# Gate logits of the second expert layer: rows through DRAM and VectorE's transpose, gate weights stationary in column groups

## What was changed

The rows `ys` of the unit before are written to a DRAM buffer, read back in 32-row blocks, and transposed by VectorE, like the rows of the next unit. TensorE no longer transposes them. Gate weights are the stationary operand, 32 columns (8 used) for each of four parts of the 512 features, each part in its own column group of the array, and the 256 transposed rows move; the four partial results lie in four groups of 32 partitions of one PSUM bank. ScalarE copies them to SBUF, and a product with a 0/1 matrix adds the four parts and puts the rows back on the partitions. Places in the program move too: on TensorE the two steps go from the first product into the second one, on VectorE the logits are taken after the next unit's rows are split, and one xT_lo part comes ahead of the eviction. The rows of the last unit still take the old way.

```diff
+                def write_y(u):
+                    wait_alone(sp, s_yb, u * (NQ * 16) - (NQ * 16 - 1))
+                    sp.dma_start(y_rows.rearrange("(t p) d -> p t d", p=P), ys[:, :, 0:DM]).then_inc(s_ywrite, 16)
+                def read_y(u):
+                    wait_alone(sp, s_ywrite, u * 16)
+                    for q in range(NQ):
+                        sp.dma_start(yb[q * Q:(q + 1) * Q, :, :],
+                                     y_rows[:, q * P:(q + 1) * P].rearrange("(a t) d -> t a d", t=Q)).then_inc(s_yb, 16)
...
                     wait_alone(sp, s_xsfree[l], u)
+                    if l == 0:
+                        write_y(u)
                     load_blocks(row + j * (2 * P), w, l)
+                    if l == 0:
+                        read_y(u)
...
+                def part_copy(u):
+                    act.wait_ge(s_part, u)
+                    a.activation(part_sb[:, :], ps_part, ACT.Copy).then_inc(s_partsb, 1)
...
ScalarE, unit:
-                    if routes(l, u):
-                        yT_copy(u, 0)
...
-                    if routes(l, u):
-                        yT_copy(u, 1)
...
-                    if routes(l, u):
-                        route_exp(u)
                     split_next(w, l, par, pair, j, 2)
                     xT_hi_part(u + 1, 0)
                     xT_hi_part(u + 1, 1)
+                    if routes(l, u):
+                        part_copy(u)
+                        route_exp(u)
                     split_next(w, l, par, pair, j, 3)
...
+                def y_T(u, t):
+                    if t == 0:
+                        dve.wait_ge(s_yb, u * (NQ * 16) + (NQ * 16 + 1))
+                    half = slice(t * NQ, (t + 1) * NQ)
+                    v_.transpose(yb_t[:, half, :].rearrange("p a d -> p (a d)"),
+                                 yb[:, half, :].rearrange("p a d -> p (a d)")).then_inc(s_ybT, 1)
...
VectorE, unit:
                     hT_lo_part(u, 2, w)
-                    if routes(l, u):
-                        take_logits(u)
-                        choose_next(u)
                     split_next(w, l, par, pair, j, 1)
                     hT_lo_part(u, 3, w)
+                    if routes(l, u):
+                        y_T(u, 0)
+                        y_T(u, 1)
                     rows_T(u + 1, 0)
                     rows_T(u + 1, 1)
                     split_next(w, l, par, pair, j, 2)
                     xT_lo_part(u + 1, 0)
+                    xT_lo_part(u + 1, 1)
+                    if routes(l, u):
+                        take_logits(u)
+                        choose_next(u)
+                    evict(u, 0, w)
                     if routes(l, u):
                         route_b_next(u)
-                    evict(u, 0, w)
-                    xT_lo_part(u + 1, 1)
                     split_next(w, l, par, pair, j, 3)
                     evict(u, 1, w)
...
+                def next_parts(u):
+                    pe.wait_ge(s_ybT, u * 2)
+                    blocks = yb_t[:, :, :]
+                    for k in range(KT):
+                        last = t_.matmul(ps_part[k * Q:(k + 1) * Q, :].rearrange("p (a c) -> p a c", c=Q), wg2_blocks[:, k, :],
+                                         blocks[:, :, k * Q:(k + 1) * Q], start=True, stop=True)
+                    last.then_inc(s_part, 1)
...
                 def next_logits(u):
-                    pe.wait_ge(s_yTsb, u * 2)
+                    pe.wait_ge(s_partsb, u)
+                    for t in range(2):
+                        last = t_.matmul(ps_L[:, t, :], part_sb[:, t * P:(t + 1) * P], add_parts, start=True, stop=True)
+                    last.then_inc(s_L, 1)
...
TensorE, unit:
-                    first_product(u, 0, w, par)
+                    for q in range(FT // 2):
+                        first_product(u, q, w, par)
+                    second_product(u, 0, w, par, range(0, FT // 2))
                     if routes(l, u):
-                        next_T(u, 0)
-                    first_product(u, 1, w, par)
-                    if routes(l, u):
-                        next_T(u, 1)
-                    first_product(u, 2, w, par)
+                        next_parts(u)
+                    second_product(u, 0, w, par, range(FT // 2, 3 * FT // 4))
                     if routes(l, u):
                         next_logits(u)
-                    first_product(u, 3, w, par)
-                    second_product(u, 0, w, par, range(0, FT // 2))
+                    second_product(u, 0, w, par, range(3 * FT // 4, FT))
+                    second_product(u, 1, w, par, range(0, FT // 2))
                     if routes(l, u):
                         next_ranks(u)
-                    second_product(u, 0, w, par, range(FT // 2, FT))
-                    if w == 2:
-                        second_product(u, 1, w, par, range(0, FT))
+                    second_product(u, 1, w, par, range(FT // 2, FT))
```

More of the change, by code:

```diff
@@ L67, in build_program @@
     assert FEAT == P and 2 * D == P and TOK % P == 0 and H % 4 == 0 and E % 2 == 0 and 2 * REST == P
+    y_rows = nc.dram_tensor("y_rows", [2 * P, DM], F32, kind="Internal").ap()
     routed = [nc.dram_tensor(f"routed{l}", [E * CAP, ROW], F32, kind="Internal").ap() for l in range(2)]
@@ L77, in sem @@
             return ctx.enter_context(nc.semaphore(name))
-        consts = sb("consts", [P, 3 * FEAT + KT * 2 * GW + KT * E])
+        consts = sb("consts", [P, 3 * FEAT + KT * 2 * GW + KT * E + KT * Q + E])
         w_sb = consts[:, 0:3 * FEAT].rearrange("p (w f) -> p w f", f=FEAT)
@@ L83, in build_program @@
         wg2 = consts[:, 3 * FEAT + KT * 2 * GW:3 * FEAT + KT * 2 * GW + KT * E].rearrange("p (k e) -> p k e", e=E)
+        after = 3 * FEAT + KT * 2 * GW + KT * E
+        wg2_blocks = consts[:, after:after + KT * Q].rearrange("p (k e) -> p k e", e=Q)
+        add_parts = consts[:, after + KT * Q:after + KT * Q + E]
         w_phi_hi, w_phi_lo = [sb(f"w_phi_{n}", [P, 3, FEAT], F32R) for n in ("hi", "lo")]
@@ L135, in build_program @@
         ys_out = sb("ys_out", [P, 2, ROW])
-        yT = sb("yT", [P, 2, KT, P])
+        yb = sb("yb", [P, 2 * NQ, DM // NQ])
+        yb_t = sb("yb_t", [P, 2 * NQ, DM // NQ])
+        yT = yb_t[:, :, :].rearrange("p (t k) c -> p t k c", t=2)
+        part_sb = sb("part_sb", [P, 2 * P])
         id_i = sb("id_i", [P, 2], I32)
@@ L210, in build_program @@
         ps_YT = bank(6)
+        ps_part = bank(0, 2 * P)
         ps_L = bank(7, 2 * E).rearrange("p (t e) -> p t e", e=E)
@@ L275, in build_program @@
         s_nobody = sem("s_nobody")
+        s_ywrite = sem("s_ywrite")
+        s_yb = sem("s_yb")
+        s_ybT = sem("s_ybT")
+        s_part = sem("s_part")
+        s_partsb = sem("s_partsb")
         s_yT = sem("s_yT")
@@ L409, in _ @@
                 sp.wait_ge(s_gate[l], 2)
+                if l == 0:
+                    sp.sem_inc(s_yb, 1)
                 def other_fills(par, pair, u0, l=l):
@@ L447, in _ @@
                 sp.wait_ge(s_xsfree[l], n)
+                if l == 0:
+                    write_y(n)
                 load_blocks(0, 2, l)
+                if l == 0:
+                    read_y(n)
                 wait_alone(sp, s_xs[l], (n + 1) * (XS_DMAS * 16))
@@ L658, in route_exp, with yT_copy @@
                     a.activation(expd[:, 0:2, :], shifted[:, 0:2, :], ACT.Exp).then_inc(s_expd2, 1)
-                def yT_copy(u, t):
-                    act.wait_ge(s_yT, u * 2 + (t - 1))
+                def yT_copy(t):
+                    act.wait_ge(s_yT, t + 1)
                     a.activation(yT[:, t, :, :].rearrange("p k t -> p (k t)"), ps_YT, ACT.Copy).then_inc(s_yTsb, 1)
+                def part_copy(u):
+                    act.wait_ge(s_part, u)
+                    a.activation(part_sb[:, :], ps_part, ACT.Copy).then_inc(s_partsb, 1)
                 def send_copy(u):
+                    act.wait_ge(s_ys[0], u * 2)
                     act.wait_ge(s_sent2, u * 32 - 16)
@@ L679, in single @@
                     relu(u, 0)
-                    if l == 0:
-                        yT_copy(u, 0)
                     hT_hi_half(u, 0)
-                    if l == 0:
-                        yT_copy(u, 1)
                     relu(u, 1)
@@ L721, in _ @@
                     n = all_units(act, l)
-                    yT_copy(n, 0)
-                    yT_copy(n, 1)
+                    yT_copy(0)
+                    yT_copy(1)
                     send_copy(n)
@@ L1019, in evict @@
                         dve.wait_ge(s_xsfree[l], u + 1)
+                        if l == 0:
+                            dve.wait_ge(s_ywrite, u * 16 + 16)
                         if isinstance(u, int):
@@ L1055, in single @@
                     if l == 0:
-                        route_b_next(u)
+                        take_logits(u)
+                        choose_next(u)
                     evict(u, 0, 1)
@@ L1060, in single @@
                     take_meta(u + 1)
+                    if l == 0:
```

(44 more changed lines are left out.)

## The computation

```python
def _moe2_ref(x, w_gate, w1, w2):
    logits = x @ w_gate                      # [4608, 8]
    expert_idx = np.argmax(logits, axis=1)
    probs = np.exp(logits - logits.max(-1, keepdims=True))
    probs /= probs.sum(-1, keepdims=True) + 1e-09
    gate_w = probs[np.arange(N), expert_idx]
    for e in range(E):
        mask = expert_idx == e
        h = np.maximum(x[mask] @ w1[e], 0.0)
        out[mask] = gate_w[mask, None] * (h @ w2[e])
```

## Baseline

| what | before |
|---|---|
| median of 3 runs (lowest to highest) | 1484.47 us (1483.07 to 1485.65) |
| the profiled execution's own time; its span | 1486.69 us; 1485.0 us |
| TensorE matmul busy | 1436.9 us (97%) |
| VectorE busy | 830.8 us (56%) |
| ScalarE busy | 540.4 us (36%) |
| share of TensorE in the chain that ended last | 92% |
| TensorE busy from 520 to 1000 us, first expert layer | 479.82 of 480.00 us |
| VectorE busy in the same stretch | 253.71 us |
| DMA engines' mean busy share in the same stretch | 0.31 |

### Its profile

One profiled execution on the slowest core, in us unless ns is written; L12 is line 12 of the kernel. 1 busy time (PEld: TensorE's weight loads), 2 busy tenths in 40 slices (PEclk: granted clock), 3 DMA queues, 4 the chain that ended last, 5 costly groups with the idle time before them and its releaser, 6 DMA issues.

```text
span 1485.0 us, 29128 instructions
## 1 busy us (share of the span) xinstructions
PE 1436.9 (97%) x10305; PEld 1325.9 (89%) x10306; DVE 830.8 (56%) x1694; ACT 540.4 (36%) x798; POOL 187.9 (13%) x169
## 2 busy tenths in 40 slices
PE   7999999999998899999999999997999999999996
PEld 6999999999998798989889988987988889989995
DVE  5677777777774646454556546346345355254432
ACT  3444445445464323323344424223133133133210
POOL 1001101001024401010101011013111111110100
PEclk9999999999998899999999999998999999999998
DMA  3353234243231614414225414116144243135111
GB/s 105 91 190 113 79 114 139 67 129 116 77 96 48 219 51 150 156 39 156 95 87 162 142 45 143 43 43 214 50 154 157 69 174 118 57 135 168 57 30 35
DMA packets 128184, 160.14 MB, mean 108 GB/s; under 512 B 54028, under 2 KB 101132, under 8 KB 119952
## 3 DMA queue, kind: packets, MB, share of 16 engines
q1 hardware_dynamic: 116560, 126.11, 27.6%
q0 software_dynamic: 11440, 33.25, 5.8%
q10 hardware_dynamic: 144, 0.28, 0.1%
HBM read 120.95 MB, written 43.70 MB: 111 GB/s over the span
## 4 chain that ended last, share of the span: by engine, by line
PE 92%; DVE 2%; DMA 1%; SPq 1%; issue 1%; POOL 1%; ACT 1%; DVEq 0%; POOLq 0%; ACTq 0%
PE ps L1179 10%; PE ps L1267 10%; PE ps L1269 9%; PE ps L1268 9%; PE ps L1281 9%; PE ps L1282 9%; PE ps L1283 9%; PE ps L1149 7%; PE ps L1121 3%; PE ps L1122 2%; PE ps L1123 2%; PE ps L1245 2%; PE ps L1135 2%; PE ps L1238 1%; PE ps L1165 1%
## 5 line engine op out<-in xcount | busy, mean ns | idle before, releaser
L1267 PE MATMUL ps<-xT_hi,w_hi 128*128 128x256 f32 x1184 | 342.0, 289 | 12.8 <-DVE xT_lo L1002 12.1
L1268 PE MATMUL ps<-xT_hi,w_lo 128*128 128x256 f32 x1184 | 336.7, 284 | 0.0
L1269 PE MATMUL ps<-xT_lo,w_hi 128*128 128x256 f32 x1184 | 336.7, 284 | 0.0
L653 ACT ACTIVATE hT_hi<-ps 128x512 fp32r<-128x512 f32 x148 | 88.5, 598 | 518.2 <-PE ps L1269 518.2
L1014 DVE SCALAR_TENSOR_TENSOR hT_lo<-ps,hT_hi 128x512 fp32r<-128x512 f32 x148 | 102.1, 690 | 272.3 <-ACT hT_hi L653 266.7
L1267 PEld LDWEIGHTS ps<-xT_hi,w_hi 128*128 128x128 f32 x1184 | 228.7, 193 | 17.1 <-issue 12.3
L1281 PE MATMUL ps<-w_hi,hT_hi 128*128 128x512 f32 x592 | 232.4, 393 | 0.0
L1282 PE MATMUL ps<-w_lo,hT_hi 128*128 128x512 f32 x592 | 230.7, 390 | 0.0
L1283 PE MATMUL ps<-w_hi,hT_lo 128*128 128x512 f32 x592 | 230.3, 389 | 0.0
L1268 PEld LDWEIGHTS ps<-xT_hi,w_lo 128*128 128x128 f32 x1184 | 228.8, 193 | 0.8
L1269 PEld LDWEIGHTS ps<-xT_lo,w_hi 128*128 128x128 f32 x1184 | 228.6, 193 | 0.0
(11 more groups left out here) (180 smaller groups left out, 2036.2 us busy)
## 6 DMA issues: line engine op xcount, KB each, us to landing
w_raw<-w SPq DMA_DIRECT2D x64, 1024.0 KB, 6.7
qk<-qk_in SPq DMA_DIRECT2D x64, 320.0 KB, 4.0
xs<-routed SPq DMA_DIRECT2D x156, 128.0 KB, 3.1
vv<-v_in SPq DMA_DIRECT2D x32, 256.0 KB, 3.2
routed<-nobody_row SPq DMA_DIRECT2D x20, 264.0 KB, 3.6
v_last<-v_last_in SPq DMA_DIRECT2D x32, 64.0 KB, 2.8
xs<-routed SPq DMA_DIRECT2D x24, 64.0 KB, 3.3
out<-ys,id_i POOLq DMA_INDIRECT x44
```

Source lines behind the costliest of these rows:

```text
L1267: t_.matmul(o, hi[:, k, cols], xT_hi[:, k, 0:w * P], start=(k == 0), stop=False)
L1268: t_.matmul(o, lo[:, k, cols], xT_hi[:, k, 0:w * P], start=False, stop=False)
L1269: last = t_.matmul(o, hi[:, k, cols], xT_lo[:, k, 0:w * P], start=False, stop=(k == KT - 1))
```

## Timing with the edit

New time over old: 1.0128, so slower.

The change takes 1503.34 us (median of 4 runs, 1501.10 to 1506.84) against 1484.91 us before (median of 4, 1483.07 to 1485.65). The ratio is 1.0128, with a 95% interval of 1.0104 to 1.0152: slower by 1.3%. The profiled execution took 1504.85 us, its span is 1503.1 us, 18.1 us above the span of before.

A forecast was written before the change was run, and what follows sets the result against it. TensorE was taken to bound the kernel, busy for 97% of the span. 4 us lost and 12 saved were summed to a gain near 7 us, giving 1478 us with a range of 1463 to 1493.

The forecast's parts named there:

- What leaves TensorE and what replaces it: Per 256-row unit, 2.56 us leave TensorE; 0.7 and 0.42 us replace them, saving about 1.45 us before waits.
- Ordinary units: Eleven ordinary units of the first expert layer wait 0.3 us and save about 1.1 us each.
- Units that split weights: Seven units: TensorE waits about 2 us for rows transposed by VectorE behind the last hT_lo piece; about 0.6 us net lost.
- Single units: The two single units come out even, because their shorter run leaves little time for the two transfers.
- The other way round: Slow transfers, 8.5 instead of 2.9 us, stall seven units some 4 us more each; with column groups gaining nothing, 1495 us.

## Looking back

### Why the prediction was wrong

The change was forecast to gain about 7 us, with a range of 1463 to 1493 us; it took 1503.3 us, 18.4 us more than before. The main cause: the routing rows now pass through VectorE, at a place where it is late, and TensorE, which had no gaps in the first expert layer, waits for them. In the units of 256 rows that split weights it is VectorE's order that makes them late, in the units of 128 rows (single units) the transfer to DRAM and back. The layer's units became 18.1 us longer in sum: the seven units that split weights lost 14.0 us, the two single units 14.9, and all others saved 10.8. The forecast had these three at a loss of 4, at nothing, and at a saving of 12 (which makes 8, not 7). With the single units put back to the old way, TensorE taking the gate parts 2.7 us later and VectorE splitting the third weight piece behind the choice of the expert, the wait for the rows fell to 0.2 us and the kernel took 1475.2 us, with the same transfers, transposes and products in the other units.

**What leaves TensorE and what replaces it: right.** 2.56 us per unit were to leave, and about 1.1 us to come. Eight instructions of the gate parts took 0.57 us and the small products 0.45 us. The column groups seem to overlap: eight instructions with 256 moving columns took 0.07 us each, where the kernel's other matmuls with 256 columns follow each other at 0.12 us; no run has the same products in one column group, so the overlap is not shown apart. The Trainium skill, "TensorE: Matmul & The Clock Gate", section "Measured speedup vs the span model", states 2.38 times for three column tiles; the trace agrees in direction, with four groups and plain float32 operands. With the new products alone, on the transposes of before, the kernel took 1474.45 us, 10.5 us less than before. That is the whole gain found in any run: the trip through DRAM added nothing to it.

**Ordinary units: nearly right.** They were to save about 1.1 us each and saved 0.93.

**Units that split weights: right mechanism, wrong size.** The step was that TensorE waits about 2 us there, since VectorE's transposes stand behind the last hT_lo piece and the split before it, and that 0.6 us net remain as a loss. The net loss was 1.99 us each. The wait was sized nearly right: 2.3 us on average, and with the transfers left out 1.95 us in each of the seven units. The saving against it was 1.25 us (an undisturbed unit takes 24.03 us instead of 25.28), not 1.45. The rest, about 1.0 us each, is what the sum left out: a gap can lower the clock. Nearly all of it lies in three of the seven units, the one with the longest wait (2.89 us) and the two behind single units, where the granted clock came to 0.72 to 0.74 over 6 us. Without transfers, after a gap of 1.95 us the matmuls of the second product followed each other at 0.43 us instead of 0.23 in some units; two of them took 27.6 us, three with the same gap and no fall 26.2, and the two behind single units, in which the clock was low at or just after the start, 30.1 and 27.5.

**Single units: the step that failed.** They were to "come out even", because their shorter run leaves little time for the two transfers: the wait was named and put at no more than what the unit saves. Each lost 7.5 us. A write and a read back, one after the other, ended 9 us after the write was issued and 12 us after the first unit's start, while the row transposes stand in VectorE's order ahead of the hT_lo piece on which the second product depends. VectorE stood still for 5.78 and 4.53 us, TensorE for 4.18 and 2.93 us, and in the first of them TensorE then ran at a granted clock of 0.67 and 0.64. Without the transfers these units took 17.4 us, so 5.3 of the 7.5 us are the transfers'. The other 2.2 us, by the timeline, are the ranks at the very end of the unit: TensorE waits up to 0.5 us for VectorE's choice, has nothing behind it, and reaches the next unit's first matmul 2.0 to 2.6 us after the last rank. With the single units put back to the old way, ranks among the matmuls again, these gaps were gone.

**The other way round: right side, wrong reason.** The strongest way to a slower kernel was said to be slow transfers behind the 1 MB weight pieces, which stall the seven units 4 us more each, for 1495 us. Its own terms do not give that figure: 7 times 4 us on top of the forecast of 1478 us make 1506 us, above the range. That the measured time is close to this is luck. The slow transfers were there, a write of up to 9.5 us, and the chain of waits runs through them in four of these units. But with the transfers left out the seven waits fell only from 15.8 to 13.7 us, and the units took 27.34 us on average instead of 27.31. Behind the transfers stood a second path of nearly the same length, VectorE's own order.

### What to carry to other kernels

Moving work off the bounding engine pays only if what it hands on is back before that engine reaches the place where it is wanted; look for that place in the tightest unit (here the one that also splits weights, and the half-size one), since the mean of busy time, VectorE's 56%, says nothing about it. A step that waits for a long transfer must not stand in an engine's order ahead of work that the bounding engine needs sooner. The chain of waits names the path that ended last, not how much later it ended than the next one: take that path away before blaming it. A change with two halves is best run by halves: here the products alone gave all of the gain.

### What was not expected

- The lower clock after a short gap of TensorE can cost 1.4 us beside the 2 us of the gap itself. With the transfers left out, of the units with such a gap that did not follow a single unit, those in which the clock fell behind it took 27.6 us and those in which it did not 26.2; why it fell only in some of them stays open. After an idle time of 4.18 us the step from matmul to matmul stayed at 0.43 us instead of 0.23 for over 6 us.
- With the single units alone put back to the old way, each became 7.5 us faster but gave only 5.0 us to the whole (10.0 us for two). The unit behind it then met a scatter that the single unit had started and that was still under way: ScalarE waited 2.19 us for it in the first of these units, and TensorE 4.5 us at the end of that queue.
- Time with no releaser ("issue") grew from 0.7 us before to 7.1 us, all of it at the first matmul of a unit. With the ranks as the last work of a single unit it was 2.0 and 2.6 us; with the single units put back to the old way all such time came to 2.4 us. The Trainium skill, "Runtime: NRT & Kernel Launch", section "Instruction fetch mechanics", says that a taken branch can cost a stall for the fetch of instructions; no run here shows whether that, the loop's register loads, or both make up these 2 us.
